# Splitting batch 0's first spatial operands ahead of the last tile's statistics

## What was changed

ScalarE makes the first two splits (`round_v(0)`, `round_v(1)`) right after group 3 of `in_proj(2)` is copied out, before it rounds `w_out` and copies out groups 4 to 7. VectorE makes their rests before `normalise(2)` instead of after it. The splits wait for eight of the twelve normalised blocks (tiles 0 and 1); the wait for all twelve stands before `round_v(4)`, the first of batch 1, and VectorE has no wait of its own for them any more. The definitions of `round_v`, `round_g` and `out_copy` move up unchanged but for these two waits.

```diff
+            def round_v(m):
+                b, d = m // CT, m % CT
+                if m == 0:
+                    act.wait_ge(vn_done, CT * (NT - 1))
+                if m == CT:
+                    act.wait_ge(vn_done, CT * NT)
+                if m >= 2:
+                    act.wait_ge(sp_done, m - 1)
...
                 nc.scalar.activation(wsph[:, s, :], src, ACT.Copy).then_inc(wsp_hi, 1)
                 if s >= NC - CT:
                     relu_in(NT - 1, range(s - NC + CT, s - NC + CT + 1))
+            round_v(0)
+            round_v(1)
             act.wait_ge(wout_loaded, 16)
             for d in range(CT):
                 nc.scalar.activation(wouth[:, d, :], woutraw[:, d, :], ACT.Copy).then_inc(wout_hi, 1)
-            relu_in(NT - 1, range(CT, 2 * CT - 1))
...
-            act.wait_ge(vn_done, TOK // P)
-            round_v(0)
-            relu_in(NT - 1, range(2 * CT - 1, 2 * CT))
-            round_v(1)
+            relu_in(NT - 1, range(CT, 2 * CT))
...
-            normalise(NT - 1)
...
-            dve.wait_ge(vn_done, TOK // P)
             rest_v(0)
             rest_v(1)
+            normalise(NT - 1)
             dve.wait_ge(in_out, 8 * NT)
```

More of the change, by code:

```diff
@@ L545, in out_copy @@
                                          out_ps[(2 * c + h) % 4][:, 0:HS], ACT.Copy).then_inc(out_sb, 1)
-            act.wait_ge(vn_done, TOK // P)
+            act.wait_ge(wsp_loaded, 48)
+            act.wait_ge(w2_lo, NT * FT)
+            act.wait_ge(w1_lo, NT * FT)
+            for s in range(NC):
+                src = wsp_raw[:, s, :] if s < NC - 1 else wsp_raw5[:, 0, :]
+                nc.scalar.activation(wsph[:, s, :], src, ACT.Copy).then_inc(wsp_hi, 1)
+                if s >= NC - CT:
+                    relu_in(NT - 1, range(s - NC + CT, s - NC + CT + 1))
             round_v(0)
-            relu_in(NT - 1, range(2 * CT - 1, 2 * CT))
             round_v(1)
+            act.wait_ge(wout_loaded, 16)
+            for d in range(CT):
+                nc.scalar.activation(wouth[:, d, :], woutraw[:, d, :], ACT.Copy).then_inc(wout_hi, 1)
+            relu_in(NT - 1, range(CT, 2 * CT))
             for b in range(B):
```

## The program it belongs to

```python
def _moe2_ref(x, w_in, w_spatial, b_spatial, w_out):
    h = np.maximum(x @ w_in, 0.0)
    u, v = (h[..., :d_ff // 2], h[..., d_ff // 2:])
    mu = np.mean(v, axis=-1, keepdims=True)
    var = np.mean((v - mu) ** 2, axis=-1, keepdims=True)
    v_n = (v - mu) / np.sqrt(var + 1e-06)
    v_s = np.einsum('ts,bsd->btd', w_spatial, v_n) + b_spatial[None, :, None]
    gated = u * v_s
    return (gated @ w_out).astype(np.float32)
```

## The kernel as it stood

| what | before |
|---|---|
| time, median of 3 runs (range) | 492.65 us (492.41 to 494.12) |
| the profiled execution: its time / its span | 492.82 us / 491.0 us |
| TensorE (PE) busy | 476.1 us, 97% |
| VectorE (DVE) busy | 206.0 us, 42% |
| ScalarE (ACT) busy | 170.4 us, 35% |
| GpSimd (POOL) busy | 100.9 us, 21% |
| granted TensorE clock | 0.997 of full speed |
| PE idle from 380 us to the end, by the waits view | 1.3 us, once, before L1025, for DVE vl L769; apart from it 0.2 us of weight load |
| one split of `vn` on ACT (L534) / its rest on DVE (L769) | 0.85 us / 0.96 us |

### Profiler output for the unedited kernel

The page is one execution under the profiler, slowest core; times in us unless marked ns, Lnnn a source line. Parts: engine busy times, 40 slices in busy tenths (PEclk is TensorE's granted clock), DMA queues, the critical chain, the costliest instruction groups (busy, mean ns, idle before and its releaser), DMA issues.

```text
span 491.0 us, 7335 instructions
## 1 busy us (share of the span) xinstructions
PE 476.1 (97%) x2736; PEld 406.7 (83%) x2736; DVE 206.0 (42%) x339; ACT 170.4 (35%) x301; POOL 100.9 (21%) x87
## 2 busy tenths in 40 slices
PE   5889999999999999999999999999999989999997
PEld 4768787888888888888888888888888879999997
DVE  3789896522224733222222541222221873631630
ACT  1434364532325524323232423233331751222212
POOL 2435332322222211222222211222222050000000
PEclk9899999999999999999999999999999999999999
DMA  8988860800000000000000004100002000011003
GB/s 290 409 288 266 282 249 1 342 0 0 0 0 0 1 0 1 0 0 0 0 1 1 1 0 175 51 0 0 0 0 85 1 0 1 0 65 64 1 1 128
DMA packets 8146, 33.24 MB, mean 68 GB/s; under 512 B 832, under 2 KB 2496, under 8 KB 5824
## 3 DMA queue, kind: packets, MB, share of 16 engines
q1 hardware_dynamic: 8128, 32.98, 18.4%
HBM read 29.84 MB, written 3.15 MB: 67 GB/s over the span
## 4 chain that ended last, share of the span: by engine, by line
PE 84%; DVE 9%; DMA 3%; issue 2%; ACT 1%; SPq 0%; DVEq 0%; POOLq 0%; POOL 0%
PE bank L1025 10%; PE bank L940 9%; PE bank L941 9%; PE bank L942 9%; PE bank L930 9%; PE bank L931 9%; PE bank L932 9%; PE bank L1040 7%; DVE qd L599 2%; PE bank L954 2%; PE bank L959 2%; PE bank L955 2%; DMA tab<-decay 2%; PE bank L985 1%; PE bank L986 1%
## 5 line engine op out<-in xcount | busy, mean ns | idle before, releaser
L338 POOL TENSOR_TENSOR w2l<-w2raw,w2h 128x512 fp32r<-128x512 f32 x48 | 63.8, 1329 | 213.6 <-ACT w2h L437 213.6
L670 DVE SCALAR_TENSOR_TENSOR hl<-bank,hh 128x512 fp32r<-128x512 f32 x48 | 33.2, 691 | 167.7 <-ACT hh L443 167.7
L930 PE MATMUL bank<-uth,w1h 128*128 128x512 f32 x192 | 75.0, 391 | 0.4 <-DVE utl L660 0.4
L932 PE MATMUL bank<-uth,w1l 128*128 128x512 f32 x192 | 74.7, 389 | 0.0
L931 PE MATMUL bank<-utl,w1h 128*128 128x512 f32 x192 | 74.7, 389 | 0.0
L940 PE MATMUL bank<-hh,w2h 128*128 128x512 f32 x192 | 74.7, 389 | 0.0
L941 PE MATMUL bank<-hl,w2h 128*128 128x512 f32 x192 | 74.7, 389 | 0.0
L942 PE MATMUL bank<-hh,w2l 128*128 128x512 f32 x192 | 74.7, 389 | 0.0
L443 ACT ACTIVATE hh<-bank 128x512 fp32r<-128x512 f32 x48 | 28.7, 598 | 88.4 <-PE bank L932 88.4
L437 ACT ACTIVATE w2h<-w2raw 128x512 fp32r (+1 forms) x48 | 30.3, 630 | 67.0 <-PE bank L942 67.0
L930 PEld LDWEIGHTS bank<-uth,w1h 128*128 128x128 f32 x192 | 36.0, 188 | 8.2 <-DVE utl L660 0.8
(11 more groups left out here) (86 smaller groups left out, 687.9 us busy)
## 6 DMA issues: line engine op xcount, KB each, us to landing
att<-attn SPq DMA_DIRECT2D x7, 1152.0 KB, 7.6
w1raw<-w SPq DMA_DIRECT2D x4, 1024.0 KB, 8.0
w2raw<-w SPq DMA_DIRECT2D x4, 1024.0 KB, 7.7
att<-attn SPq DMA_DIRECT2D x10, 384.0 KB, 4.7
out_T<-stage SPq DMA_DIRECT2D x7, 384.0 KB, 2.3
tab<-decay SPq DMA_DIRECT2D x8, 258.0 KB, 3.4
winraw<-w_in SPq DMA_DIRECT2D x1, 2048.0 KB, 11.5
wsp_raw<-w_sp SPq DMA_DIRECT2D x1, 1920.0 KB, 7.4
```

The costliest lines, as they stand in the source:

```text
L338: nc.gpsimd.tensor_tensor(w2l[k][:, :], w2raw[:, f, :], raw(w2h[k])[:, :], ALU.subtract).then_inc(w2_lo, 1)
L670: nc.vector.scalar_tensor_tensor(out=hl[k][:, :], in0=hid_ps[k][:, :], scalar=0.0, in1=raw(hh[k])[:, :], op0=ALU.max, op1=ALU.subtract).th ...
L930: mm(hid_ps[k][:, :], w1h[k][:, s], uth[t % 2][:, c, :], start=(c == 0), stop=False)
L932: m = mm(hid_ps[k][:, :], w1l[k][:, s], uth[t % 2][:, c, :], start=False, stop=(c == CT - 1))
```

## Timing with the edit

New time over old: 0.9964, so close to no change.

| | before | after |
|---|---|---|
| time, median (range), 20 runs each | 493.55 us (492.36 to 495.74) | 491.66 us (490.71 to 493.47) |
| ratio after / before, 95% interval | | 0.9964 (0.995 to 0.9977) |
| profiled execution: time / span | 492.82 / 491.0 us | 491.26 / 489.5 us |
| in_proj's last matmul, start | 403.03 us | 403.02 us |
| spatial(0)'s first matmul, start | 404.75 us | 403.25 us |

A forecast was written before the change was run, and what follows sets the result against it. The prediction took TensorE to bound the kernel, busy 97% of the span. Closing the gap before spatial(0), with nothing added to TensorE, gave 492.65 - 1.4 = 491.25 us, range 490.7 to 492.1.

The forecast's parts named there:

- The gap was the whole stake: Between in_proj and spatial(0): TensorE's 1.33 us idle time closes, spatial(0) starting at 403.26 us in place of 404.75.
- The size: Whole kernel: 1.5 us less at most, 1.33 by the idle time; 1.4 us taken, 0.28% less.
- What moved stayed inside slack: In in_proj: w_out rounding starts up to 1.7 us later, group 4 is copied out until about 397.6, without delaying TensorE.
- the tightest point: Group 4's copy on ScalarE: ends about 397.6 us, TensorE wants its bank near 398.0, leaving 0.4 us.
- the prediction's strongest way to the other side: ScalarE late for group 4, splits or w_out copies running slower: missing by 1.7 us, the kernel ends near 493.0 us.
- The statistics could wait: VectorE's last tile: statistics begin some 4 us later, normalisation ends near 406.5 us, before the first gate at about 409.9.

## Afterwards

### Why the prediction was right

**The gap was the whole stake: right.** The prediction said that TensorE stood idle 1.33 us between in_proj and spatial(0), waiting for VectorE's rest of the first split, and that the change would close the gap. This is the main cause of the measured outcome, 491.66 us against 493.55 (ratio 0.9964, 0.995 to 0.9977). The first matmul of spatial(0) started at 403.25 us instead of 404.75, 403.26 having been forecast. From in_proj's last matmul on the kernel became 1.49 us shorter (86.48 against 87.97 us). When part of the gap was left open, part of the gain was missing: with the waits narrowed and VectorE's rests still behind the normalisation, TensorE was idle 0.26 us and the stretch took 86.98 us.

**The size: right, slightly low.** The sum took 1.4 us, a middle between the idle time of 1.33 and the distance of 1.5 from start to start. The traces give the second, 1.49 us. Matmuls overlap, so an idle time is counted only from the modelled end of the last one, and the saving is the shift of the next one's start. To the last matmul the gain is 1.54 us, since the first pair behind the gap had also taken 0.42 us instead of 0.34. The timed ratio makes 1.8 us; the 0.3 us beyond the gap lie inside the interval, and no run settles whether they are real.

That the time itself, 491.66 us, lies inside the stated range of 490.7 to 492.1 is in part luck. The sum started from 492.65 us, a median of three runs, and 20 runs of the same kernel gave 493.55. From there the same 1.4 us leads to 492.15. The start was 0.9 us low and the medians' difference of 1.89 us was 0.5 larger than forecast, so the two errors partly cancelled.

**What moved stayed inside slack: right, and close.** The prediction named ScalarE's copy of group 4 as the tightest point and gave it 0.4 us. It had about 0.57: the copy ended at 397.19, 0.62 us before group 6's first matmul at 397.81, and the hand-over takes 0.05, as measured with both splits made twice, where the copy came late. Two sizes in that step were off, in opposite directions. The bank was wanted 0.2 us earlier than the 398.0 read from the start of group 5's copy. The copy ended 0.4 us earlier than the forecast 397.6, mostly because ScalarE's splits, back to back, follow each other at 0.73 us where the prediction charged 0.85 each. Nothing ran slower in its new place, which was the prediction's strongest way to the other side: the four roundings of w_out took 2.18 us in both kernels. With both splits made twice, 1.47 us more work ahead of this copy, TensorE stood idle there and lost 0.90 us, which is the added work less the slack. So the danger was real.

**The statistics could wait: right.** Their normalisation was forecast to end near 406.5, ahead of a first gate at 409.9; they were at 406.24 and 409.78. What the prediction didn't say is that this slack depends on ScalarE's part of the change. With VectorE's new order but ScalarE's old one, VectorE waited for the second split until 406.23, the normalisation ended at 417.66, the first gate and the third rest followed behind it, and TensorE stood still 5.0 us, with another 2.8 us lost to a lower granted clock behind it. The kernel took 500.76 us, 1.3% more than before, though the gap it was to close was closed.

**The parts do not add up.** By the time behind in_proj, narrowing the waits and nothing else gave 0.99 us; the narrow waits with ScalarE's new order gave 0.98, which is no more; the narrow waits with VectorE's new order cost 6.6 us against before (94.56 against 87.97). All three together gave 1.49. ScalarE's early splits are worth nothing by themselves and are what makes VectorE's order affordable.

This agrees with the Trainium skill, "Perfetto Trace Analysis", section "Optimization Strategy": once the limiting engine is known, look for the gaps on it, find whose semaphore each one waits for, and make that dependency start sooner. The trace agrees: the one gap on TensorE behind the first 82 us was 1.33 us long, and with its dependency started sooner the first matmul behind it came 1.49 us sooner after in_proj's last.

### What to carry to other kernels

When a matmul stream stops, look at what its operand really depends on. Here a wait for twelve blocks stood where six were needed, but narrowing the wait gave only two thirds of the gain, since the producer on VectorE still stood behind unneeded work in program order. Before work is moved ahead on one engine, follow what it now has to wait for and what stands behind it: the same reordering that gained half a microsecond with its input early lost several with its input late. Read the price of a gap from the shift of the next start, not from the idle time.

### What the runs showed of the hardware

In the run with a 5.0 us stall of TensorE (VectorE's new order with ScalarE's old one) the granted clock was already falling before the end of the stall (0.92 on average over it) and stood at 0.50 for the first 5.92 us of matmuls behind it. That is the lower of the two levels, 1.2 instead of 2.4 GHz. A 384-column matmul started every 0.32 us there and every 0.173 us at full clock; the price was 2.8 us on top of the stall, the slower first pair included. The idle times of 1.33, 0.75 and 0.26 us in the other kernels left the granted clock at 1.00. The Trainium skill, "TensorE: Matmul & The Clock Gate", section "Wait — 56ns, not 53.3ns?", puts the distance from start to start of matmuls at the lower clock at the number of columns over 1.2 GHz. By this the estimate for 384 columns is 320 ns, and the trace agrees with its 0.32 us. For full clock the same section adds about 2.5 ns to the columns over 2.4 GHz, which makes an estimate of 162.5 ns; here the measured 173 ns is longer, and the measurement decides.

The runs of one kernel spread by more than the effect, and much of the spread goes with the mean granted clock of the execution. In the kept traces of before and of the doubled splits the lower clock lay far ahead of the change: from 20 to 30 us it was 0.88 and 0.90. Of the 25 runs of before beside the experiments, the 13 with a clock of 0.999 or more had a median of 492.98 us and the other 12 one of 494.77. Among the runs at 0.999 or more, the full change stood at 491.26 us (12 runs, timed in an earlier series), the kernel with only the waits narrowed and the one with VectorE's part undone both at 491.65 (5 and 6 runs), and the full change with doubled splits at 492.25 (6 runs). The full change is thus 0.39 us ahead of the two half-closed gaps and 0.99 us ahead of the doubled splits, where the traces showed 0.50 and 0.90. The groups were formed after the runs were known and are small, so this supports the traces and does not replace them.
